# Attention and two expert layers on one core: the start of attention and the hand-over to the experts are reordered

### What is the reference?

```python
def _attn_ref(q, k, v, n_global, n_local):          # B, H, S, D = 4, 8, 768, 64
    scores = scale * np.matmul(q, k.transpose(0, 1, 3, 2))
    rel = pos[:, None] - pos[None, :]
    is_global = pos[None, :] < int(n_global)        # 8
    is_local = (rel >= 0) & (rel < int(n_local))    # 96
    keep = is_global | is_local
    dist = np.where(is_global & ~is_local, float(n_local), np.abs(rel))
    scores = np.where(keep, scores - slopes[:, None, None] * dist, -1000000000.0)
    a = np.exp(scores - np.max(scores, axis=-1, keepdims=True))
    a = a / (np.sum(a, axis=-1, keepdims=True) + 1e-09)
    return np.matmul(a, v)

def _moe_ref(x, w_skip, w_gate, w1, w2):            # x 3072 x 512, 8 experts, 1024 hidden
    do_compute = x @ w_skip > 0                     # other rows pass unchanged
    logits = xc @ w_gate; e_idx = np.argmax(logits, axis=1)
    ...
    h = np.maximum(xc[mask] @ w1[e], 0.0)
    y[mask] = gate_w[mask, None] * (h @ w2[e])
    out[do_compute] = xc + y

def _moe2_ref(x, w_gate, w_val, w_out):             # 512 -> 1536 -> 512
    return ((1.0 / (1.0 + np.exp(-(x @ w_gate)))) * (x @ w_val)) @ w_out
```

### What does the change do?

At the start TensorE no longer waits for the router's weights before the first scores (it does before their first use, in the second batch), and the 24 matmuls for no result after each of the first two rounds' scores are gone. The values' first load moves ahead of the third tile of queries and keys. The six operations on 320 columns that turn distances into masked ones become four (and one more ahead of them). The guard 1e-9 on the sums of the exponentials is added as a tensor instead of a constant. In the last batch the low parts of the rows (`lastl`) are shared otherwise between GpSimd (tiles 0 and 1, ahead of its waits) and VectorE (2 before the choice, 3 within it, 4 and 5 after `at_spot`), and VectorE's wait on the earlier scatters is gone. The pads of regions 0 and 1 are written first; the load of slot 1's rows waits for them alone and goes ahead of `rrow`, and the other six pads are issued once it has landed.

```diff
-            for m in range(3):
+            for m in range(2):
                 load_qk(m)
             load_v(0)
-            for m in range(3, RAWS):
+            for m in range(2, RAWS):
                 load_qk(m)
...
-            for e in range(NE):
+            for e in range(2):
+                pad_region(e)
+            sp.wait_ge(srow_in, 16)
+            for e in range(2, NE):
                 pad_region(e)
...
+            for t in range(2):
+                last_low_pool(t)
             all_scattered(NB - 1)
             for t in range(NQ // 2):
                 pool.wait_ge(mixed_stored[t], 16 * (NB - 1))
             pool.dma_start(srow[:], table[0:SLOT, :].rearrange("(t p) c -> p t c", p=P)).then_inc(first_in, 16)
-            for t in range(4):
-                pool.wait_ge(last_hi, t + 1)
-                pool.tensor_tensor(lastl[:, t], xs[(NB - 1) % 2][:, t, 0:DM], lasth[:, t].bitcast(f32), ALU.subtract)\
-                    .then_inc(last_lo_pool, 1)
             rows_past(NB)
...
+            pool.wait_ge(next_padded, 16)
+            pool.wait_ge(st_done, 1)
+            pool.dma_start(srow[:], rows_of(1)).then_inc(srow_in, 16)
             pool.dma_start(rrow[:], rows_of(0)).then_inc(rrow_in, 16)
-            pool.wait_ge(rest_padded, 16 * (NE - 1))
-            pool.wait_ge(st_done, 1)
             for t in range(NQ // 2):
                 pool.wait_ge(mixed_stored[t], 16 * NB)
-            pool.dma_start(srow[:], rows_of(1)).then_inc(srow_in, 16)
+            pool.wait_ge(rest_padded, 16 * (NE - 2))
...
-            link(dve.tensor_scalar(near[:], dist[:], 0.0, None, ALU.is_ge))
-            link(dve.memset(near[:, P + GLOB:WIN], 0.0))
+            link(dve.tensor_scalar(near[:], dist[:], 0.0, BIG, ALU.is_lt, ALU.mult))
+            link(dve.memset(near[:, P + GLOB:WIN], BIG))
+            link(dve.tensor_tensor(dist[:], dist[:], near[:], ALU.add))
...
-            link(dve.scalar_tensor_tensor(near[:], dist[:], n_loc, near[:], ALU.is_lt, ALU.mult))
-            link(dve.scalar_tensor_tensor(away[:], away[:], n_glob, near[:], ALU.is_lt, ALU.is_gt))
-            link(dve.tensor_tensor(dist[:], dist[:], near[:], ALU.mult))
-            link(dve.scalar_tensor_tensor(dist[:], away[:], n_loc, dist[:], ALU.mult, ALU.add))
-            link(dve.scalar_tensor_tensor(near[:], near[:], -1.0, away[:], ALU.add, ALU.add))
-            link(dve.scalar_tensor_tensor(dist[:], near[:], -BIG, dist[:], ALU.mult, ALU.add))
+            dve.tensor_scalar(near[:], dist[:], n_loc, BIG, ALU.is_ge, ALU.mult)
+            link(dve.tensor_scalar(away[:], away[:], n_glob, BIG, ALU.is_ge, ALU.mult))
+            link(dve.tensor_tensor(dist[:], dist[:], near[:], ALU.add))
+            link(dve.scalar_tensor_tensor(dist[:], away[:], n_loc, dist[:], ALU.add, ALU.min))
...
-                dve.tensor_scalar(rsum[:, n % 2], sums[:, n % RING], 1e-9, None, ALU.add).then_inc(norm_chain, 1)
+                dve.tensor_tensor(rsum[:, n % 2], sums[:, n % RING], guard[:], ALU.add).then_inc(norm_chain, 1)
...
-            for t in range(NQ // 2):
-                dve.wait_ge(scattered[t], 32 * (NB - 1))
-            last_low(4)
+            last_low(2)
             dve.wait_ge(logit_done, 2 * NQ * NB)
             for part in range(3):
                 choose(NB, part, parts_last[0])
             gates(NB)
-            last_low(5)
+            last_low(3)
             take_ranks(NB, parts_last)
             last_rows()
+            for t in range(4, NQ):
+                last_low(t)
             next_rows(NB, parts_last)
...
             pe.wait_ge(const_ready, 1)
-            pe.wait_ge(router_loaded, 16)
...
+                            if b == 1 and g == 2:
+                                pe.wait_ge(router_loaded, 16)
...
-                    if n < 2:
-                        keep_busy(24)
```

More of the change, by code:

```diff
@@ L124, in build @@
         rsum = small("rsum", [P, 2, 2, 2], f32)
+        guard = small("guard", [P, 2, 2], f32)
         logit = small("logit", [P, NQ, NE + 1], f32)
@@ L341, in build @@
         zeroed = sem("zeroed")
-        spot_done = sem("spot_done")
         at_spot_done = sem("at_spot_done")
@@ L350, in build @@
         first_padded = sem("first_padded")
+        next_padded = sem("next_padded")
         rest_padded = sem("rest_padded")
@@ L569, in pad_region @@
                 dst = table[bass.ds(row, SLOT), :].rearrange("(t p) c -> p t c", p=P)
-                sp.dma_start(dst, pad[:]).then_inc(rest_padded if e else first_padded, 16)
-            for e in range(NE):
+                sp.dma_start(dst, pad[:]).then_inc((first_padded, next_padded)[e] if e < 2 else rest_padded, 16)
+            for e in range(2):
+                pad_region(e)
+            sp.wait_ge(srow_in, 16)
+            for e in range(2, NE):
                 pad_region(e)
@@ L666, in _ @@
             pool.tensor_copy(before[:], before_f[:])
+            pool.memset(guard[:], 1e-9)
             pool.memset(chosen[:].bitcast(f32), 0.0)
@@ L685, in _ @@
                 .then_inc(pad_ready, 1)
-            pool.iota(spot[:], pattern=[[1, SLOT]], base=0, channel_multiplier=0, **loose).then_inc(spot_done, 1)
+            pool.iota(spot[:], pattern=[[1, SLOT]], base=0, channel_multiplier=0, **loose).then_inc(pad_ready, 1)
             def split0(j):
@@ L741, in scatter, with last_low_pool @@
                                             xs[(b - 1) % 2][:, t, :], None).then_inc(scattered[t // 2], 16)
+            def last_low_pool(t):
+                pool.wait_ge(last_hi, t + 1)
+                pool.tensor_tensor(lastl[:, t], xs[(NB - 1) % 2][:, t, 0:DM], lasth[:, t].bitcast(f32), ALU.subtract)\
+                    .then_inc(last_lo_pool, 1)
             def body(b):
@@ L1005, in last_rows @@
                 dve.wait_ge(row_done, 1)
-                dve.wait_ge(spot_done, 1)
+                dve.wait_ge(pad_ready, 2)
                 for t in range(NQ):
@@ L1903, in _ @@
                     pe.wait_ge(at_spot_done, t + 1)
-                    if t < 4:
+                    if t < 2:
                         pe.wait_ge(last_lo_pool, t + 1)
                     else:
-                        pe.wait_ge(last_lo, t - 3)
+                        pe.wait_ge(last_lo, t - 1)
                     for c in (2 * half, 2 * half + 1):
```

### What did one profiled run look like?

The page is one execution under the profiler, slowest core; times in us unless marked ns, Lnnn a source line. Parts: engine busy times, 40 slices in busy tenths (PEclk is TensorE's granted clock), DMA queues, the critical chain, the costliest instruction groups (busy, mean ns, idle before and its releaser), DMA issues.

```text
span 1000.3 us, 19531 instructions
## 1 busy us (share of the span) xinstructions
PE 959.4 (96%) x7050; PEld 821.7 (82%) x7051; DVE 636.8 (64%) x1464; ACT 495.6 (50%) x1094; POOL 197.1 (20%) x214
## 2 busy tenths in 40 slices
PE   6999889797999999998999999999999999999998
PEld 6988778686999999977888888888888888888887
DVE  3666666563566546458777778467777657776553
ACT  2788587422454334325444556344455544454443
POOL 3302530530111111301322200132230002323100
PEclk8999899988999999999999999999999999999999
DMA  8488876675677727443221234521122432220342
GB/s 320 152 310 294 317 265 233 252 252 203 234 242 249 235 94 252 165 161 105 64 64 43 64 87 135 191 72 64 42 64 75 136 118 73 64 57 8 85 137 95
DMA packets 60055, 151.82 MB, mean 152 GB/s; under 512 B 5952, under 2 KB 12096, under 8 KB 57920
## 3 DMA queue, kind: packets, MB, share of 16 engines
q1 hardware_dynamic: 53872, 129.58, 39.0%
q0 software_dynamic: 6096, 21.10, 6.0%
HBM read 122.26 MB, written 28.40 MB: 151 GB/s over the span
## 4 chain that ended last, share of the span: by engine, by line
PE 74%; DMA 3%; DVE 2%; SPq 1%; issue 1%; POOL 0%; ACT 0%; POOLq 0%; DVEq 0%
PE bank L1986 33%; PE bank L1709 13%; PE bank L1711 13%; PE bank L1710 13%; PE bank L1921 1%; DMA row_table<-pad 1%; SPq L568 1%; PE bank L1976 1%; DMA srow<-row_table 1%; DMA row_table<-xs,row_i 1%; DVE pick L974 1%; DMA xq<-mixed 0%; PE bank L2039 0%; SPq L570 0%; DVE xl L1354 0%
## 5 line engine op out<-in xcount | busy, mean ns | idle before, releaser
L1986 PE MATMUL bank<-xh,ws_h 128*128 128x512 f32 x490 | 191.0, 390 | 1.6 <-ACT p L1632 1.6
L1986 PE MATMUL bank<-xh,ws_l 128*128 128x512 f32 x490 | 190.8, 389 | 0.0
L1986 PE MATMUL bank<-xl,ws_h 128*128 128x512 f32 x490 | 190.8, 389 | 0.0
L810 POOL TENSOR_TENSOR p<-p,p 128x512 f32<-128x512 f32 x35 | 46.3, 1323 | 391.6 <-DVE p L1331 391.6
L1709 PE MATMUL bank<-woh,hh 128*128 128x512 f32 x288 | 113.0, 392 | 0.0
L1711 PE MATMUL bank<-woh,hl 128*128 128x512 f32 x288 | 112.3, 390 | 0.0
L1710 PE MATMUL bank<-wol,hh 128*128 128x512 f32 x288 | 112.2, 390 | 0.0
L1986 PEld LDWEIGHTS bank<-xh,ws_h 128*128 128x128 f32 x490 | 92.0, 188 | 21.5 <-ACT p L1632 2.1
L1986 PEld LDWEIGHTS bank<-xl,ws_h 128*128 128x128 f32 x490 | 92.0, 188 | 19.0
L1986 PEld LDWEIGHTS bank<-xh,ws_l 128*128 128x128 f32 x490 | 92.0, 188 | 19.0
L1436 ACT ACTIVATE prob<-score,lowest 128x192 f32<-128x192 f32 (+1 forms) x192 | 83.1, 443 | 14.5 <-DVE lowest L948 14.4
(11 more groups left out here) (277 smaller groups left out, 2100.5 us busy)
## 6 DMA issues: line engine op xcount, KB each, us to landing
wraw<-in_w_dram SPq DMA_DIRECT2D x64, 512.0 KB, 5.4
vs<-in_values_of_dram SPq DMA_DIRECT2D x16, 1152.0 KB, 6.0
graw<-in_w_gated_dram SPq DMA_DIRECT2D x36, 512.0 KB, 3.7
woraw<-in_w_out_dram SPq DMA_DIRECT2D x72, 256.0 KB, 2.6
raw<-in_qk_dram SPq DMA_DIRECT2D x48, 320.0 KB, 5.9
mixed<-xs SPq DMA_DIRECT2D x12, 512.0 KB, 4.8
xq<-mixed SPq DMA_DIRECT2D x12, 512.0 KB, 6.1
out_dram<-ostage SPq DMA_DIRECT2D x22, 256.0 KB, 2.0
```

Source lines behind the costliest of these rows:

```text
L810: pool.tensor_tensor(p7[:], p7[:], p1[:], ALU.add).then_inc(u3_done, 1)
L1986: ins = pe.matmul(bank, w[:, a + k], x[:, q, k], start=(first and k == 0 and i == 0), stop=(k == 1 and i == 2), skip_group_check=not first)
```

### How fast was the old version?

| What | Value |
|---|---|
| median of the timed runs | 997.85 us |
| profiled execution | 1001.84 us |
| its span | 1000.3 us |
| PE busy over the span | 959.4 us (96%) |
| PE matmuls on `ident` for no result, 2.91 to 9.46 us | 40 records, 6.55 us |
| PE idle before the first scores | 5.88 us, ended at 15.34 us |
| last of the six first bias tables, VectorE | started 9.60 us, 0.18 us long |
| issue of the router's load; its time to landing | 6.14 us; 9.1 us |
| PE busy from 31.00 to 45.00 us; granted clock | 14.00 us; 1.00 |
| last batch: first step of choice (L968) | 194.52 us |
| load of slot 0's rows from the table (L755) | issued 194.42 us; loads of `srow` land in 5.0 us at least |
| transposes of slot 0's rows (L1898), first start | 202.48 us |
| PE wait on `srow` at L1921 | 6.8 us |
| granted clock, 230 to 236 us, 236 to 240 us, 240 to 260 us | 0.67, 0.64, 1.00 |
| transposes of slot 1 (L1921), of a later slot | 1.97 us, 0.87 us |

### Did it help?

New time over old: 0.9904, so faster.

The changed kernel takes 989.07 us (988.58 to 989.28, four runs), the kernel before in the same comparison 997.64 us (994.92 to 998.49). The ratio is 0.9904, 95% interval 0.9885 to 0.9923: 8.6 us faster, where the prediction had 26.6 us less (971 us, 965 to 980).

The account below looks back on a forecast made before the run. PE, 96% busy, was taken as the limit nearly everywhere, so only its idle or useless stretches could be won. Start 16 us plus hand-over 12 us make 28 us, a bit less for what goes wrong: 971 us, range 965 to 980.

Parts of the forecast that it names:

- The first transposes of probabilities come at about 13 us instead of 30.92.: Start: without the router's wait and useless matmuls, scores begin at 9.46 us and the first transposes come at about 13 us.
- Of about 17.5 us, 1.5 us go for gaps in the filling pipeline; the rest stays until the end.: Start: about 17.5 us saved, less 1.5 us for pipeline gaps that let the clock fall, counted as 16 us.
- `pick` and GpSimd's four subtractions leave the chain; PE then waits for slot 0's rows and gains 2.8 us.: Hand-over: 5.16 us of `pick` leave the chain; PE's transposes move from 202.48 to about 199.7 us, gaining 2.8 us.
- Slot 1's rows land before the first product ends, which ends PE's wait of 6.8 us and the slow clock after it.: Hand-over, slot 0's first product: PE's 6.8 us wait goes, with slow clock of 1.1 us (transposes) and 1.6 us (matmuls).
- The six late pads delay the next weights, but these have about a product's time to spare.: Hand-over: the late pads hold back the next weights, with about a product's time of slack.
- the 12 us forecast for the whole hand-over: Hand-over: earlier transposes (2.8 us) and the end of the wait for slot 1's rows with its slow clock, together 12 us.
- The shorter mask and the guard are off PE's path.: The shorter mask and the guard do not lie on PE's path; no gain was counted for them.
- The other side, a clock at half speed from 31 to 60 us that eats the whole gain,: Start: gaps keep 1.2 GHz, 28.75 us of PE work doubles, time about 1000 us; chance of slower 0.02.

### Why was the prediction wrong?

It forecast 26.6 us (971 us), and 8.6 came: 989.07 us against 997.64. The main cause: each of the two parts moved work so that a new wait of PE arose, and gave most of its gain back to it. At the start, VectorE's bias tables fell among GpSimd's splits of weights (PE idle for 5.77 us). At the hand-over, the six late pads held back the next expert's weights (PE idle for 7.37 us). With the weights' loads issued ahead of the late pads the kernel took 982.27 us; with all bias tables built at the start it took 981.62 us. With both it took 974.53 us, 14.5 us less than the changed kernel and 3.5 us from the 971 that were forecast.

- **The first transposes of probabilities come at about 13 us instead of 30.92.** They came at 17.87 us: 13 us were saved and not 17.9. The idle row before the first scores had been read as the wait for the router's weights alone. Without that wait PE began at 10.38 us, stopped for 3.50 us in the middle of the first scores and went on at 14.64 us. With only the router's wait put back the kernel took 991.78 us, 2.7 us more by the medians and 1.4 by the ratios, and the first result of attention still came 9.8 us earlier than in the kernel before (24.77 against 34.53 us). So the matmuls for no result were the larger part of what had stood in the way.
- **Of about 17.5 us, 1.5 us go for gaps in the filling pipeline; the rest stays until the end.** The 1.5 us were well sized. Between the first transposes and the first result the lead fell by 1.7 us (13.05 to 11.35), at a granted clock of 0.57 in that stretch (17.87 to 23.18 us) against 1.00 in the kernel before. The step that failed first is the other half of the sentence: it took a lead in the first round for a lead at the end of attention. The weights of expert 0 arrive when they did, and so do GpSimd's splits of them (20.9 to 34.8 us now, 20.5 to 34.3 before). Attention moved under them: the bias tables of round 3, once behind the splits, now fell among them. VectorE's table operations, 0.22 us long before, took up to 2.36 us, PE waited 5.77 us and then ran at a slow clock (0.76 from 31 to 45 us, the wait included), and a lead of 10.9 us in round 1 was 3.3 us in round 4. With all tables built while VectorE was idle before the first scores, 10.2 us of lead were left in round 8 and the kernel was 7.5 us faster. The Trainium skill, "SBUF — State Buffer", section "Who interferes with whom", says that a VectorE `tensor_scalar` in a two-port mode, and any VectorE operation with two SBUF inputs beside a GpSimd operation that reads SBUF, share a port pair with GpSimd, and that the later one waits for the other's whole instruction. By that rule a table operation waits for up to one subtraction; the trace agrees (2.36 us beside one of 2.44 us).
- **`pick` and GpSimd's four subtractions leave the chain; PE then waits for slot 0's rows and gains 2.8 us.** Right in mechanism and size: `pick` fell from 5.16 to 0.21 us, PE waited for the rows, and from the last attention result to the first product it became 26.2 instead of 29.1 us.
- **Slot 1's rows land before the first product ends, which ends PE's wait of 6.8 us and the slow clock after it.** They landed in time (PE transposed them without a wait at 212.19 us), and that wait went. What it had been worth was then lost by the next step.
- **The six late pads delay the next weights, but these have about a product's time to spare.** This is the second step that failed: they had nothing to spare. The slack was counted to the weights' use by PE in the next expert. Their first use is ScalarE's split, and two of these splits stand in ScalarE's order ahead of the last quarter of slot 0's hidden rows. An estimate from the two traces: in the changed kernel PE needed that quarter 5.2 us after it began the transposes of slot 1 (212.19 to 217.41 us), so in the kernel before, with slot 1's rows in time, it would have needed it at about 232.1 us (226.84 plus 5.2); it was ready at 232.60. The load had then gone out 6.1 us after the first product began (221.39 against 215.29 us), and the pads, all issued by 218.52 us, did not hold it. In the changed kernel the late pads wait for slot 1's rows and then take 7.3 us to be issued, so that the load went out 13.9 us after the product began (215.15 against 201.22). PE waited 7.37 us, then ran at a granted clock of 0.74 from 225 to 236 us. The stretch from the first product to slot 2 kept its length (44.6 against 44.2 us). With the four loads ahead of the six pads the load went out after 5.9 us, PE waited for no hidden rows, and the stretch took 37.4 us. Of the 12 us forecast for the whole hand-over the traces leave 2.5 us (last attention result to slot 2's transposes, 73.3 us before and 70.8 after). The hand-over's edits alone in the kernel before gave 996.49 us against 997.16, ratio 0.9985 (0.9965 to 1.0004): nothing that can be told from zero.
- **The shorter mask and the guard are off PE's path.** Nothing speaks against it: the start's edits alone gave 7.4 us (989.72 us), the hand-over's alone 0.7 us, both without mask and guard, and the whole is 8.6 us. They were not tried by themselves.
- **The other side, a clock at half speed from 31 to 60 us that eats the whole gain,** did not come: with the tables built at the start the granted clock was 1.00 from 31 to 45 us. Where it fell in the changed kernel there, it fell with PE's wait of 5.77 us.

The start's edits alone measured 7.4 us (ratio 0.9918, 0.9896 to 0.9939), more than the 3.3 to 3.7 us that the first rounds explain. The remainder goes with stalls of PE that come and go between executions of the kernel before: the trace with the hand-over's edits alone, which has the same start, shows 1.2 us of them between 20 and 184 us where that of the kernel before shows 6.2 us. Their mechanism is only read from traces, and whether and why the new start has fewer of them stays open.

### What carries over to other kernels?

Before work is put behind a wait because its reader is far away, follow each in-order engine back through what stands ahead of that reader in its program: a load's first reader may be a split on ScalarE that blocks something else. Compare the time at which an input is ready with the time at which it would be needed once the wait in front is gone (here 232.6 against about 232.1 us), since that difference is all the slack there is. When one stage moves earlier and another is tied to transfers, lay both timelines over each other at the new offset: operations of VectorE and GpSimd that never met before may now meet. Fillers of the issue order, like late pads, belong behind the loads that some engine's order depends on.

### What did the runs show of the hardware that was not expected?

- PE can stand still while the profile names no semaphore that it waits for, and such a stall ended 1.3 to 1.6 us after a 16 KB transfer of instructions had landed. By the packets of the traces, landed and resumed: 13.4 and 14.64 us in the changed kernel; 13.0 and 14.45, 13.4 and 14.92, 13.5 and 14.90 with loads moved, with tables moved and with the start alone; 102.1 and 103.41, 146.6 and 148.26, 160.5 and 162.05 in the kernel before. The stalls lasted 0.94 to 4.3 us, with the DMA engines fully busy (in the three of the kernel before, 395 to 407 GB/s). The Trainium skill, "Runtime: NRT & Kernel Launch", section "Instruction fetch mechanics", says that a sequencer fetches its instructions in 16 KiB blocks over a DMA queue of its own and that this is mostly hidden. The size agrees with the trace (51 transfers of 16 KB in the changed kernel); that it is hidden does not hold at these places, if the stalls are such fetches. That PE waited for these instructions, and that the busy DMA engines delay the fetch, is inferred and was not tried.
- Writing the guard as a sum of two tensors does not keep it clear of GpSimd: at 33.40 us in the changed kernel it took 1.37 us and at 33.50 us in the kernel before, as a constant, 0.79 us, both ending with GpSimd's subtraction; alone each takes 0.16 us. The scoring operation beside it, which reads PSUM and one SBUF tensor, kept its 0.35 us.
